# A rolled loop over the expert items, and GpSimd sharing the first weight split, in an attention and two-layer expert kernel

### Which function is being tuned?

```python
def attention(q, k, v):                     # 2 x 8 heads, 576 tokens, head width 64
    scores = q @ k.T / 8.0
    mask = scores >= kth_largest(scores, 32)
    return softmax(where(mask, scores, -1e9)) @ v

def dense(x, w_in, w_out, alpha):           # 1152 tokens, 512 -> 2048 -> 512
    h = x @ w_in
    return (maximum(h, 0) + alpha * minimum(h, 0)) @ w_out

def experts(x, w_gate, w_noise, noise, w1, w2):   # 8 experts, 512 -> 1024 -> 512
    noisy = x @ w_gate + log1p(exp(x @ w_noise)) * noise
    top2 = two_largest(noisy)
    weight = softmax(noisy[top2])
    for e in range(8):
        for k in range(2):
            mask = top2[:, k] == e
            out[mask] += weight[mask, k] * (maximum(x[mask] @ w1[e], 0) @ w2[e])
    return out
```

### Which lines change?

The first pair of items is no longer unrolled: the loop starts at pair 0, and every engine reads the number of pairs before it. The low parts of weight pieces 5, 6 and 7 of the first item move from VectorE (inside item 0) to GpSimd (before its scatters of blocks 7 and 8). The slot numbers and weights of block 8 are worked out ahead of item 0 instead of inside it. The numbers 0 to 319 are written by GpSimd into `h_sb` after the scatters of blocks 0 to 6, where they were written into `xe` ahead of them, and VectorE copies them after the fourth `last_prelu` instead of after the first. The low part of piece 4, the low part of block 8's rows and their casts on ScalarE change places in the order of their engines. Left out below are the declaration of the semaphore `pool_wl` and the change of a constant's name.

```diff
         def pairs_before_last(eng):
             return eng.value_load(pairs_i[0:1, 0:1], min_val=EXPERTS // 2 - 1, max_val=MAX_PAIRS - 1)
 
-        def each_item(eng, item, more=None):
-
-
-            for par in range(2):
-                item(par, 0, par)
-            if more is None:
-                eng.wait_ge(route, mark["items"])
-                more = pairs_before_last(eng)
-            with eng.Fori(1, more) as i:
+        def each_item(eng, more, item):
+
+
+            with eng.Fori(0, more) as i:
                 for par in range(2):
                     item(2 * i + par, i, par)
             for par in range(2):
@@ -381,7 +377,7 @@
         q_flat = q_high[:, :, :].rearrange("p h n -> p (h n)")
         x2_parts = [[q_flat[:, 0:MODEL], q_flat[:, MODEL:2 * MODEL]], [g_parts[:, 1, a, :] for a in range(2)]]
         slot_hot = [g_parts[:, 0, n, 0:GROUP] for n in range(2)]
-        slots_int = xe[:, 0, 2, 0:GROUP].bitcast(I32)
+        slots_int = h_sb[:, 0:GROUP].bitcast(I32)
         x2_first = [xe[:, 1, 1, :], xe[:, 1, 0, :]]
         hot_place = expo[:, 2, 0:2 * EXPERTS * EARLY].rearrange("p (k e b) -> p k e b", k=2, e=EXPERTS)
         hot_one = expo[:, 2, 0:2 * EXPERTS].rearrange("p (k e) -> p k e", k=2)
@@ -617,7 +613,7 @@
                                                  op0=ALU.is_gt, op1=ALU.add))
                 step(v3.tensor_tensor_scan(upto_e, ones[:, 0:EXPERTS], groups, 0.0, ALU.mult, ALU.add))
                 step(v3.tensor_scalar(pairs_i[:, :], upto_e[:, EXPERTS - 1:], -1.0, None, ALU.add))
-                step(v3.tensor_scalar(pairs_i[:, :], pairs_i[:, :], 1, None, ALU.logical_shift_right))
+                step(v3.tensor_scalar(pairs_i[:, :], pairs_i[:, :], 1, None, ALU.logical_shift_right), "pairs")
 
             def list_items():
 
@@ -675,28 +671,29 @@
             place_early(ps_pt4)
             dve.wait_ge(pe_scores, HEADS * BLOCKS)
             weights_of(0, EARLY, 0, x2[:, 0:EARLY, WEIGHT], weight[:, 0:EARLY])
-            last_prelu(0)
-            dve.wait_ge(row_count, 1)
-            step(v3.tensor_copy(slots_row, slots_int), "slots_row")
             for c in range(3):
-                if c:
-                    last_prelu(c)
+                last_prelu(c)
                 last_low_g(c)
                 if c == 1:
                     low_x2(0, x2_again[:, 0:MODEL])
             last_prelu(3)
+            dve.wait_ge(row_count, 1)
+            step(v3.tensor_copy(slots_row, slots_int))
             score_tokens(EARLY, EARLY + 1, 1)
             pick_experts(EARLY, EARLY + 1, 1)
             last_low_g(3)
             weights_of(EARLY, EARLY + 1, 1, x2_first[0][:, WEIGHT:], x2_again[:, WEIGHT:])
             place_block(EARLY, 1, ps_pt4)
-            for c in range(8 - LATE_PIECES):
+            for c in range(4):
                 low_weights(c, 0, c + 1)
+            low_x2(1, x2_now[:, 0:MODEL])
 
             score_tokens(BLOCKS - 1, BLOCKS, 2)
             pick_experts(BLOCKS - 1, BLOCKS, 2)
-            low_x2(1, x2_now[:, 0:MODEL])
+            low_weights(4, 0, 5)
+            dve.sem_inc(dve_wl, POOL_PIECES)
             place_last(BLOCKS - 1, 2, ps_pt)
+            count_items()
 
             def first_low_xe(n):
                 dve.wait_ge(act_xet, n + 1)
@@ -705,10 +702,11 @@
                                                   xe_t[:, 0, k, :].bitcast(F32), ALU.subtract)
                 ins.then_inc(dve_xet, 1)
 
-            count_items()
             for n in range(3):
                 first_low_xe(n)
             list_items()
+            slots_block(BLOCKS - 1, 2)
+            weights_of(BLOCKS - 1, BLOCKS, 2, x2_first[1][:, WEIGHT:], x2_now[:, WEIGHT:])
 
             def low_he(g, m):
                 dve.wait_ge(act_he, 8 * g + m + 1)
@@ -730,13 +728,6 @@
 
                 for m in range(EK):
                     low_he(g, m)
-                    if isinstance(g, int) and g == 0:
-                        if m == 0:
-                            slots_block(BLOCKS - 1, 2)
-                            weights_of(BLOCKS - 1, BLOCKS, 2, x2_first[1][:, WEIGHT:], x2_now[:, WEIGHT:])
-                        elif m == 1:
-                            for c in range(8 - LATE_PIECES, 8):
-                                low_weights(c, 0, c + 1)
                     if not last and m >= 2:
                         low_weights(m - 2, 1 - par, 8 * g + 8 + m - 1)
                 if not last:
@@ -748,7 +739,7 @@
                 if not last:
                     low_weights(7, 1 - par, 8 * g + 16)
 
-            each_item(dve, item)
+            each_item(dve, pairs_before_last(dve), item)
 
         @block.sync
         def _(sp):
@@ -911,7 +902,6 @@
             load_weights(0, 0)
 
 
-            sp.wait_ge(route, mark["slots_row"])
             sp.wait_ge(scattered_front, 16 * FRONT)
             sp.wait_ge(scattered[0], 16 * (EARLY - FRONT))
             sp.wait_ge(scattered[1], 16 * EARLY)
@@ -1224,6 +1214,8 @@
                         pe.wait_ge(dve_wl, 8 * g + 5 + m // 2)
                     if m == 0:
                         pe.wait_ge(y_taken, 3 * g + 1)
+                    if m == 2:
+                        pe.wait_ge(pool_wl, POOL_PIECES)
                     if m == EK - 2:
                         pe.wait_ge(xe_in[par], 48 * i + 48)
                     for t in range(2):
@@ -1253,7 +1245,9 @@
                     xe_transpose(g + 1, after, 1 - par, 2)
                 second(EK - 1)
 
-            each_item(pe, item)
+            pe.wait_ge(route, mark["pairs"])
+            more = pairs_before_last(pe)
+            each_item(pe, more, item)
 
         @block.scalar
         def _(act):
@@ -1560,10 +1554,10 @@
                 high_weights(c, 0, 0)
             copy_x2(j, last=True)
             copy_x2_t(j, x2_t, ps_t)
-            high_weights(4, 0, 0)
+            high_x2(1, x2_now[:, 0:MODEL], act_x2, j + 1)
             copy_gates(j, ps_h[:, 0:2 * EXPERTS])
             softplus(j, j + 1, 2)
-            high_x2(1, x2_now[:, 0:MODEL], act_x2, j + 1)
+            high_weights(4, 0, 0)
             high_weights(5, 0, 0)
             gap_exp(j, j + 1, 2)
             high_weights(6, 0, 0)
@@ -1617,7 +1611,9 @@
                 if not last:
                     high_weights(7, 1 - par, after)
 
-            each_item(act, item)
+            act.wait_ge(route, mark["pairs"])
+            more = pairs_before_last(act)
+            each_item(act, more, item)
 
         @block.gpsimd
         def _(pool):
@@ -1798,8 +1794,6 @@
                     x_sorted, bass.IndirectOffsetOnAxis(ap=slot_i[:, k, t:t + 1].bitcast(U32), axis=0),
                     src, None).then_inc(scattered_front if k == 0 and t < FRONT else scattered[k], 16)
 
-            pool.wait_ge(pe_pv, HEADS * BLOCKS)
-            nc.gpsimd.iota(slots_int, pattern=[[1, GROUP]], base=0, channel_multiplier=0).then_inc(row_count, 1)
             pool.wait_ge(ids_ready, 3)
             pool.wait_ge(x_blank, 16 * EXPERTS)
             pool.wait_ge(x2_back, 16)
@@ -1816,7 +1810,17 @@
             pool.wait_ge(weights_moved, 2)
             for t in range(FRONT, EARLY):
                 scatter(1, t, x2[:, t, :])
-
+            pool.wait_ge(pe_ht1, 4 * (BLOCKS - 1) + 3)
+            nc.gpsimd.iota(slots_int, pattern=[[1, GROUP]], base=0, channel_multiplier=0).then_inc(row_count, 1)
+
+            def first_low_weights(c):
+                pool.wait_ge(act_wh, c + 1)
+                at = slice(c * PIECE, (c + 1) * PIECE)
+                nc.gpsimd.tensor_tensor(w_lo0[:, at], raw0[:, at], w_hi[0][:, at].bitcast(F32),
+                                        ALU.subtract).then_inc(pool_wl, 1)
+
+            for c in range(8 - POOL_PIECES, 8):
+                first_low_weights(c)
             pool.wait_ge(act_x2_early, 1)
             for n in range(2):
                 nc.gpsimd.iota(x2_first[n][:, ID:ID + 1].bitcast(I32), pattern=[[0, 1]], base=(EARLY + n) * P,
@@ -1845,7 +1849,8 @@
 
             pool.sem_inc(ye_free, 1)
             pool.wait_ge(out_blank, 16)
-            each_item(pool, item)
+            pool.wait_ge(route, mark["pairs"])
+            each_item(pool, pairs_before_last(pool), item)
 
 
 NAMES = ["q_rows", "kt_in", "v_in", "v_tail", "w_in", "w_out", "alpha", "w_gates", "noise", "w1", "w2"]
```

More of the change, by code:

```diff
@@ L73 @@
 FRONT = 4
-LATE_PIECES = 3
+POOL_PIECES = 3
 PIECE = 1024
@@ L313, in moe_program @@
         xe_first = sem("xe_first")
+        pool_wl = sem("pool_wl")
         ids_ready = sem("ids_ready")
```

### What did one profiled run look like?

One profiled execution on the slowest core, in us unless ns is written; L12 is line 12 of the kernel. 1 busy time (PEld: TensorE's weight loads), 2 busy tenths in 40 slices (PEclk: granted clock), 3 DMA queues, 4 the chain that ended last, 5 costly groups with the idle time before them and its releaser, 6 DMA issues.

```text
span 747.8 us, 13738 instructions
## 1 busy us (share of the span) xinstructions
PE 668.8 (89%) x4688; PEld 569.8 (76%) x4688; DVE 523.9 (70%) x1109; ACT 466.9 (62%) x880; POOL 395.8 (53%) x439
## 2 busy tenths in 40 slices
PE   2368777999989999999999988789999999999993
PEld 2256656887867888888888767688998989989992
DVE  5799997988769989898999134665554555555510
ACT  5588866777887787777777546624454553544511
POOL 3488799788788677777877735320220202202112
PEclk9956979999999999999999999879999999999997
DMA  9759436644507535254643749635827639357212
GB/s 293 332 181 413 124 164 241 247 164 155 209 17 264 194 128 208 99 230 157 235 160 124 277 187 362 240 104 185 262 86 246 176 119 295 107 188 238 71 24 35
DMA packets 39964, 141.01 MB, mean 189 GB/s; under 512 B 11152, under 2 KB 12176, under 8 KB 35856
## 3 DMA queue, kind: packets, MB, share of 16 engines
q1 hardware_dynamic: 35520, 130.25, 48.5%
q0 software_dynamic: 4384, 9.98, 6.0%
HBM read 113.70 MB, written 45.73 MB: 213 GB/s over the span
## 4 chain that ended last, share of the span: by engine, by line
PE 69%; POOL 12%; DMA 5%; issue 5%; ACT 4%; DVE 4%; SPq 0%; POOLq 0%; ACTq 0%; DVEq 0%
PE bank L1232 12%; PE bank L1057 10%; PE ps_scores L1216 9%; PE bank L1018 6%; PE bank L1216 6%; PE bank L995 6%; PE bank L1237 4%; PE ps_scores L948 3%; PE bank L1023 3%; POOL expo L1685 3%; PE bank L979 3%; DMA q_raw<-q_rows_dram 2%; DMA x_sorted_dram<-x,slot_i 2%; DVE top L438 2%; PE bank L1035 2%
## 5 line engine op out<-in xcount | busy, mean ns | idle before, releaser
L438 DVE MAX8 top<-rest 128x8 f32<-128x576 f32 x216 | 152.3, 747 | 0.0
L1840 POOL DMA_INDIRECT out_dram<-ye,xe x24 | 42.5, 1772 | 194.2 <-ACT ye L1597 189.4
L1685 POOL TENSOR_TENSOR expo<-scores,expo 128x576 f32<-128x576 f32 x72 | 103.8, 1442 | 64.4 <-ACT scores L1298 64.2
L450 DVE MATCH_REPLACE8 rest<-top,rest 128x576 f32<-128x576 f32 x144 | 105.8, 742 | 0.0
L1057 PE MATMUL bank<-w_out_high,g_parts 128*128 128x512 f32 x288 | 100.2, 410 | 0.0
L1232 PE MATMUL bank<-w_hi,he_t 128*128 128x512 f32 x256 | 91.9, 400 | 0.0
L655 DVE TENSOR_TENSOR w_lo<-raw,w_hi 128x1024 fp32r<-128x1024 f32 x64 | 77.9, 1225 | 18.9 <-ACT w_hi L1522 18.0
L995 PEld LDWEIGHTS bank<-v,prob_t 128*64 128x64 f32 (+1 forms) x1440 | 58.3, 147 | 29.5 <-ACT prob_t L1325 14.5
L995 PE MATMUL bank<-v,prob_t 128*64 128x65 f32 (+1 forms) x1440 | 74.0, 243 | 4.9 <-ACT prob_t L1325 4.9
L438 DVE MAX8 top<-scores 128x8 f32<-128x576 f32 x72 | 52.6, 747 | 31.2 <-ACT scores L1264 30.8
L948 PE MATMUL ps_scores<-k_parts,q_high 128*128 128x288 f32 (+1 forms) x160 | 56.0, 365 | 18.1 <-DVE q_low L495 7.9
(11 more groups left out here) (220 smaller groups left out, 1624.8 us busy)
## 6 DMA issues: line engine op xcount, KB each, us to landing
w_in_parts<-w_parts_dram SPq DMA_DIRECT2D x16, 2048.0 KB, 7.9
raw<-w_dram SPq DMA_DIRECT2D x64, 512.0 KB, 11.3
x_sorted_dram<-x_sorted_dram SPq DMA_DIRECT2D x7, 2570.0 KB, 10.8
w_parts_dram<-w_in_parts SPq DMA_DIRECT2D x4, 2048.0 KB, 9.9
q_raw<-q_rows_dram SPq DMA_DIRECT2D x18, 256.0 KB, 4.6
w_in_raw<-w_in_dram SPq DMA_DIRECT2D x4, 1024.0 KB, 11.2
w_out_raw<-w_out_dram SPq DMA_DIRECT2D x4, 1024.0 KB, 16.1
xe<-x_sorted_dram SPq DMA_DIRECT2D x7, 514.0 KB, 4.5
```

The costliest lines, as they stand in the source:

```text
L438: nc.vector.max(dst, src).then_inc(chain if r < ROUNDS - 1 else dve_top, 1)
L450: nc.vector.match_replace(rest[:, k, :], top[:, (n + k) % 4, 8 * r:8 * r + 8], src, LOWEST).then_inc(chain, 1)
L1685: nc.gpsimd.tensor_tensor(expo[:, n % 4, :], scores[:, n % SBUFS, :], expo[:, n % 4, :], ALU.mult).then_inc(pool_prob, 1)
```

### How fast was the old version?

| | before |
|---|---|
| median of 3 runs | 749.75 us (749.59 to 755.46) |
| profiled execution, its own time | 749.59 us |
| its span in the profile | 747.8 us |
| PE busy | 668.8 us, 89% |
| DVE busy | 523.9 us, 70% |
| ACT busy | 466.9 us, 62% |
| POOL busy | 395.8 us, 53% |
| chain that ended last, by engine | PE 69%, POOL 12%, DMA 5%, issue 5%, ACT 4%, DVE 4% |

### What was expected?

Between dense block and items the path was taken to run over VectorE routing, short TensorE work and DMA rows; in the items TensorE is busy throughout. The sum: 749.75 + 5.6 - 2.9 = 752.4 us, range 749.3 to 756.8.

### Faster or slower?

The kernel now needs 0.91% more time.

| | before | after |
|---|---|---|
| median of 20 runs each | 748.98 us (745.12 to 755.46) | 755.64 us (753.53 to 759.03) |
| ratio, 95% interval | | 1.0091 (1.007 to 1.011) |
| profiled execution, its own time | 749.59 us | 754.44 us |
| its span in the profile | 747.8 us | 752.5 us |
| PE, DVE, ACT, POOL busy | 668.8, 523.9, 466.9, 395.8 us | 667.4, 525.6, 466.9, 401.9 us |

The kernel became slower by 6.7 us, 0.9%. GpSimd has 6.1 us more work and TensorE none, so for TensorE what grew is waiting.

What follows compares the result with a forecast made beforehand.

Steps and rivals of the forecast that it cites:

- a worse hole and a lower clock: Strongest slower way: whole 5.6 us passes, clock low from 475 us costs some 3 us more, 758.4 us; over 1% slower: 0.05.
- the sum: Forecast for the whole kernel: 749.75 + 5.6 - 2.9 = 752.4 us.
- block 8's rank: TensorE's rank of block 8, at 487.14 us before, comes 1 to 3 us later, and so does item 0.
- the row of numbers: Numbers 0 to 319, ready at about 472.4 us, stall VectorE some 5.3 us after the fourth prelu, plus 0.3 for copying.
- block 7's rank: TensorE's rank of block 7, at 470.03 us before, slips to about 475, with the last dense matmuls: about 5 us.
- a hole of 5 us: New TensorE gap may lower its clock earlier, stretching the last dense matmuls about 2 us, and may let it return earlier.
- the wait for DMA: TensorE idled 2.9 us until 481.53 us for rows that don't come later; this takes up most of the delay.
- the rolled loop: In the items TensorE is busy throughout, so rolling the loop should cost or save next to nothing.
- GpSimd's three subtractions: Moved off VectorE in item 0, they end well before item 0's second layer asks for them; freeing VectorE gains nothing.

### Why was the prediction right about the order of size, and where it was short?

The prediction was 752.4 us, 2.7 us above the kernel before, within 1%, with a range of 749.3 to 756.8. The kernel measured 755.64 us against 748.98 us: within 1% and in the range, but the loss is 6.7 us, two and a half times what was forecast. The direction and most of the steps were right. That the time lies in the range is in part luck: its upper end left room for a worse hole and a lower clock, and what used the room was something else, a wait that the sum had put at nothing.

The main cause of the loss is that GpSimd's new subtractions of weights run just when VectorE works on the path to the first item, and that VectorE's operations wait for them. In the trace after, the operation that builds block 8's slots took 2.28 us in place of 0.45, and the first step of the count 2.15 us in place of 0.17: 3.8 us, both in the chain of waits. When the subtractions were only made to start later, both operations were back at 0.45 and 0.17 us, and the way from the end of the early routing to the first item fell from 49.05 to 45.99 us. The part of it behind block 8's rank fell from 8.90 and 8.89 us to 6.18 us at the same clock. So the two held operations cost 2.7 us on the path, the largest single part of the 6.7 us that was found; the rest is accounted for below only in part.

Point by point:

- Said: the row of numbers, now written behind the scatters, stalls VectorE for 5.3 us. It was idle for 5.50 us. Said: block 7's rank slips to about 475 us. Less the 1.3 us that this trace was late before, it came at 474.9. Right.
- Said: a hole of 5 us may bring TensorE's clock down early, stretch the last dense matmuls by 2 us and let the clock return early. The hole, idle time of TensorE ahead of block 7's rank, was 4.75 us. The granted clock was 0.54 of full from 474 to 477 us and 0.50 to 480, and the last 12 dense matmuls took 4.7 us in place of 3.0. From 483 to 489 us it was 1.00, where the trace before has 0.50, and the matmuls that bring in the early rows took 3.1 us in place of 5.7. Right, and it paid itself back. It wasn't the end of it: from 492 to 501 us the clock was at 0.50 again.
- Said: the wait for DMA absorbs most of it, and block 8's rank comes 1 to 3 us late. It came 1.0 us late.
- Said: the rolled loop costs or saves next to nothing. The eight items took 242.25 us against 242.28, and with the row of numbers put back alone, the loop still rolled, the kernel was at 1.0016 of the one before (0.9997 to 1.0036). Right, as far as this kernel goes: VectorE does idle for 1.16 to 1.43 us where it enters the loop, but TensorE didn't wait for it there.
- Said: "GpSimd's three subtractions end well before the second layer of item 0 asks for them." They end at 499.65 us, and the second layer first waits for them some 13 us later. True, and here is the step that failed: it asked when the result is needed, and not what the subtraction disturbs while it runs. The sum had no term for that. The term is 3.8 us of longer operations, of which 2.7 us reached the path.

The two parts of the change make each other worse. The late row alone on the kernel before gives 44.23 us from the early routing to the first item. Everything but the late row gives 44.61 us. The kernel before has 44.85 and 42.97 us in two traces, 43.9 in the mean, and the full change 48.68 and 49.05. From the two parts one would add up 0.3 + 0.7 = 1.0 us; the full change costs 5.0. These are single traces, and two of the same kernel lie up to 1.9 us apart. Of the 4.0 us between, 2.7 are the two held operations. About 1.0 goes with the clock: where nothing is held, the part behind block 8's rank took 6.18 and 6.03 us when its first matmuls ran at 0.50 of full (1.40 us for a group), and 5.03 to 5.15 us when they ran faster (0.82 to 0.94 us). The kernel before has a trace of either kind, so this part can't be put down to the change. Counted from the end of the early routing: with the row early, the first two subtractions start at 34.0 us and are through at 39.7, and the slot operation starts at 40.3. With the row late, they start at 39.8 us and the slot operation at 41.0, right behind.

Such a wait is what the Trainium skill describes in "SBUF — State Buffer", section "Who interferes with whom": VectorE and GpSimd share one pair of ports, which is held for a whole instruction, and a VectorE operation wants it when two of its inputs are in SBUF while GpSimd reads SBUF, or when it is of a kind that may use two ports at once, such as `tensor_scalar` on SBUF. The traces agree in what they show: the stretched operations end 0.04 to 0.2 us behind the end of a GpSimd subtraction, the two-input ones with an operand in PSUM kept their length (0.15 us for 128x8 at 492.85 us, 0.88 us for two of 128x320 at 497.20 us), and the GpSimd subtraction that came 0.09 us after one of VectorE's took 3.34 us in place of 2.36. By that rule, which I could have applied to the sum, the forecast could have had the term, if it had also seen that the subtractions would start, behind ScalarE's casts, just then.

Of the rest of the 6.7 us, 1.0 us had come about by block 8's rank, behind the late row of numbers. Some 3 us are not explained. In the first pair of traces, which lie 4.9 us apart, 3.8 us are in the way from the early routing to the first item and 1.3 us ahead of it; the medians lie 1.8 us further apart than these two executions. In a second measurement of the same two kernels the loss was 5.8 us by medians (1.0066 as a ratio, 1.0037 to 1.0096). In both traces of the change the passage began later (449.64 and 451.78 us) than in both of the kernel before (448.32 and 447.49), and where most of the time was lost the granted clock of TensorE was 0.83 on average from 170 to 180 us, or 0.77 from 120 to 130 us, where the traces of the kernel before have 1.00. The code there is the same. Whether that is chance or has a cause in the change is not settled: the kernel before with only the late row had such a dip too and began at 450.93 us.

### What carries over to other kernels?

Work that is moved to an idle GpSimd has two prices: when its result is needed, and which VectorE instructions fall into its duration. Look up the second in the timeline: if a GpSimd operation of 2.4 us may be under way when a short VectorE operation on the path starts, such an operation can cost up to that much. Only operations with their operands in SBUF were held here. A small delay elsewhere can push the two onto each other, so test the parts of a change singly and together, and look for operations with more time in the books and the same shape. Moving the GpSimd work to a later place helps only if no VectorE step of the path stands there either: here the later subtractions saved 3.1 us ahead of the first item and cost 2.3 us in the items, mainly in the first, where VectorE came late because its list of items was held. What took nearly the whole loss away was to write the row of numbers early again (1.0016 of the kernel before).

### What did the runs show of the hardware?

- A VectorE operation of 128x8 elements, 0.17 us of work, was held for 2.15 us by a GpSimd subtraction of 128x1024. In the profile that looks like busy time of VectorE and not like a wait; VectorE was 10.59 of 11 us busy from 489 to 500 us.
- The clock of TensorE decides some us of such a passage by itself. With the same kernel twice, the passage took 44.85 us with the clock at 0.50 from 480 to 489 us, and 42.97 with 0.62, 0.81 and 0.76. In the four traces with a hole of 2.16 to 4.75 us ahead of block 7's rank the clock fell earlier and was back at 1.00 for the matmuls that bring in the early rows; in the trace with 4.75 us, what this took (1.7 us in the last dense matmuls) it returned (2.6 us in the matmuls of the early rows).
- In the attention stage TensorE's clock fell in some executions to the lower of its two levels (1.2 GHz, 0.50 of full) for a short stretch, right behind short waits that other executions have as well without losing the full clock. In the first trace of the changed kernel it was so from 173.8 to 177.3 us, behind waits of 0.99 and 0.58 us, and cost 1.4 us.
